# On-chip tiles of 502 floats laid out 2048 bytes apart in place of 2016

## The edit

The distance between tiles, `TILE`, was the 2008 bytes of 502 floats rounded up to 32, that is 2016 bytes; it becomes 2048. It sets the pitch of the block sums (`x_hi`, `x_lo`, `t_sb`), of the gate tiles (`u`, `e1`, `u2`, `u3`, `h21`, `h12`, `h22`, `g_lo`, `g_hi`) and the size of their regions. `Y_BYTES` was 4 x 2016 = 8064 and is now written 8 x 1024 - 4 x 32 = 8064, so the region of the weights keeps its size; the two regions behind it are asserted to begin at a multiple of 2048. `x_raw` and `y_sb` keep their pitch of 2008. Buffers behind the regions move up. No instruction, wait or transfer is added or taken away.

```diff
-        def region(name, nbytes):
+        def region(name, nbytes, aligned=None):
             start = -(-nc.sbuf_base // 32) * 32
             sb(name, [P, nbytes // 4], F32)
+            assert aligned is None or start % aligned == 0
             return lambda n, shape, dt, byte: nc.alloc_sbuf_tensor_at(n, shape, dt, offset=start + byte)
 
-        TILE = -(-TB * 4 // 32) * 32
         KB = 1024
+        TILE = 2 * KB
...
-        Y_BYTES = 4 * TILE
+        Y_BYTES = 8 * KB - 4 * 32
...
-        wo2_hi = in_w("wo2_hi", [P, 2, C], F32R, W_BYTES + 2 * TILE)
+        wo2_hi = in_w("wo2_hi", [P, 2, C], F32R, W_BYTES + 4 * KB)
...
         SET = 2 * NC * TILE
-        in_x = region("x_sets", 2 * SET)
+        in_x = region("x_sets", 2 * SET, TILE)
         x_hi = [in_x(f"x_hi{i}", [P, NC, TILE // 4], F32R, i * SET) for i in range(2)]
         x_lo = [in_x(f"x_lo{i}", [P, NC, TILE // 4], F32R, i * SET + NC * TILE) for i in range(2)]
...
-        in_t = region("tiles", 18 * TILE)
+        in_t = region("tiles", 18 * TILE, TILE)
         u = in_t("u", [P, 4, TILE // 4], F32, 0)
         e1, u2, u3, h21 = (in_t(n, [P, TB], F32, (4 + i) * TILE) for i, n in enumerate(("e1", "u2", "u3", "h21")))
         h12 = in_t("h12", [P, TB], F32, 11 * TILE)
         h22 = in_t("h22", [P, TB], F32, 17 * TILE)
         g_lo = [in_t(f"g_lo{i}", [P, TB], F32R, at * TILE) for i, at in enumerate((13, 8, 9, 10))]
         g_hi = [in_t(f"g_hi{i}", [P, TB], F32R, at * TILE) for i, at in enumerate((14, 15, 16, 12))]
```

## The computation

```python
def _attn_ref(q, k, v, tau):                      # q, k, v: (1, 6016, 256)
    qn = q / (np.linalg.norm(q, axis=1, keepdims=True) + 1e-06)
    kn = k / (np.linalg.norm(k, axis=1, keepdims=True) + 1e-06)
    s = kn.transpose(0, 2, 1) @ qn / tau
    s = s - s.max(-1, keepdims=True)
    a = np.exp(s)
    a /= a.sum(-1, keepdims=True) + 1e-09
    return v @ a

def _moe_ref(x, w_in, w_out):                     # w_in: 256x2048, w_out: 2048x256
    h = x @ w_in
    return (h * np.clip(h + 3.0, 0.0, 6.0) / 6.0) @ w_out

def _moe2_ref(x, w_in, w_out):
    r = np.maximum(x @ w_in, 0.0)
    return (r * r) @ w_out

out = moe2(moe(attn(q, k, v, tau)))
```

## The kernel as it stood

| | |
|---|---|
| time, median of 3 runs | 1060.52 us |
| profiled execution: its own time, its span | 1061.09 us, 1059.2 us |
| TensorE matmul busy | 1047.2 us (99%), 4602 matmuls |
| TensorE weight load busy | 863.7 us (82%) |
| VectorE busy | 898.5 us (85%), 1456 instructions |
| ScalarE busy | 544.6 us (51%), 924 instructions |
| GpSimd busy | 50.5 us (5%), 65 instructions |
| share of the last-ending chain | PE 88%, DVE 8%, ACT 2%, DMA 1% |
| granted TensorE clock | 1.0 of full speed throughout |

### Profiler output for the unedited kernel

One profiled execution on the slowest core, in us unless ns is written; L12 is line 12 of the kernel. 1 busy time (PEld: TensorE's weight loads), 2 busy tenths in 40 slices (PEclk: granted clock), 3 DMA queues, 4 the chain that ended last, 5 costly groups with the idle time before them and its releaser, 6 DMA issues.

```text
span 1059.2 us, 12506 instructions
## 1 busy us (share of the span) xinstructions
PE 1047.2 (99%) x4602; PEld 863.7 (82%) x4602; DVE 898.5 (85%) x1456; ACT 544.6 (51%) x924; POOL 50.5 (5%) x65
## 2 busy tenths in 40 slices
PE   9999999999999999999999999999999999999997
PEld 8878778888888888888888888888888888888886
DVE  4888998988989898898888889888888888888785
ACT  6766565656556556655555344344444334334333
POOL 3321210000000000000000000000000000000000
PEclk9999999999999999999999999999999999999999
DMA  9700020220221221224444001002002002000000
GB/s 363 271 20 20 20 89 23 102 84 39 97 90 43 78 100 49 75 78 145 143 134 150 1 4 76 0 1 78 1 1 79 1 1 79 1 1 30 10 1 39
DMA packets 30158, 69.26 MB, mean 65 GB/s; under 512 B 2961, under 2 KB 11409, under 8 KB 30097
## 3 DMA queue, kind: packets, MB, share of 16 engines
q1 hardware_dynamic: 29520, 66.89, 17.8%
q10 hardware_dynamic: 576, 1.57, 0.4%
HBM read 44.58 MB, written 23.87 MB: 65 GB/s over the span
## 4 chain that ended last, share of the span: by engine, by line
PE 88%; DVE 8%; ACT 2%; DMA 1%; SPq 0%; issue 0%; DVEq 0%
PE ps L495 29%; PE ps L494 28%; PE ps L496 28%; PE ps L479 3%; DVE g_lo L810 2%; DVE u L927 2%; DMA k_sb<-in_k 1%; DVE h L998 1%; ACT g_hi L741 1%; DVE u L996 1%; DVE w_lo L810 0%; DVE wo_lo L810 0%; DVE h L999 0%; DVE x_lo L810 0%; DVE h L961 0%; DVE u L971 0%
## 5 line engine op out<-in xcount | busy, mean ns | idle before, releaser
L741 ACT ACTIVATE g_hi<-u 128x502 fp32r<-128x502 f32 x384 | 239.5, 624 | 380.9 <-DVE u L934 192.9
L495 PE MATMUL ps<-g_lo,wo_hi 128*128 128x502 f32 x768 | 300.6, 391 | 0.0
L494 PE MATMUL ps<-g_hi,wo_hi 128*128 128x502 f32 x768 | 297.7, 388 | 1.2 <-DVE g_lo L810 1.2
L496 PE MATMUL ps<-g_hi,wo_lo 128*128 128x502 f32 x768 | 298.4, 389 | 0.0
L810 DVE TENSOR_TENSOR g_lo<-u,g_hi 128x502 fp32r<-128x502 f32 x384 | 263.5, 686 | 10.1 <-ACT g_hi L741 10.0
L494 PE MATMUL ps<-x_hi,w_hi 128*128 128x502 f32 x672 | 263.7, 392 | 4.9 <-DVE h L998 4.3
L495 PE MATMUL ps<-x_lo,w_hi 128*128 128x502 f32 x672 | 262.4, 390 | 0.0
L496 PE MATMUL ps<-x_hi,w_lo 128*128 128x502 f32 x672 | 261.6, 389 | 0.0
L494 PEld LDWEIGHTS ps<-g_hi,wo_hi 128*128 128x128 f32 x768 | 144.8, 188 | 34.0 <-DVE g_lo L810 2.5
L495 PEld LDWEIGHTS ps<-g_lo,wo_hi 128*128 128x128 f32 x768 | 144.1, 188 | 29.7
L496 PEld LDWEIGHTS ps<-g_hi,wo_lo 128*128 128x128 f32 x768 | 144.4, 188 | 28.6
(11 more groups left out here) (98 smaller groups left out, 671.5 us busy)
## 6 DMA issues: line engine op xcount, KB each, us to landing
x_raw<-in_v SPq DMA_DIRECT2D x12, 502.0 KB, 5.6
y_dram<-y_sb SPq DMA_DIRECT2D x12, 502.0 KB, 2.7
x_raw<-y_dram SPq DMA_DIRECT2D x12, 502.0 KB, 3.9
out_y<-y_sb SPq DMA_DIRECT2D x12, 502.0 KB, 2.7
q_sb<-in_q SPq DMA_DIRECT2D x10, 512.0 KB, 14.6
k_sb<-in_k SPq DMA_DIRECT2D x8, 512.0 KB, 15.4
wo_raw<-in_w_out SPq DMA_DIRECT2D x16, 256.0 KB, 2.7
w_dram<-w_hi SPq DMA_DIRECT2D x8, 448.0 KB, 4.0
```

What stands on the lines that cost most here:

```text
L494: nc.tensor.matmul(dst, w_hi, m_hi, start=first, stop=False, skip_group_check=True)
L495: nc.tensor.matmul(dst, w_hi, m_lo, start=False, stop=False, skip_group_check=True)
L496: return nc.tensor.matmul(dst, w_lo, m_hi, start=False, stop=final, skip_group_check=True)
L741: nc.scalar.activation(g_hi[i][:, :], u[:, i, 0:TB], ACT.Copy).then_inc(g_hi_ready[i], 1)
```

## Timing with the edit

The edit hardly moved the run time (-0.2%).

The changed kernel takes 1058.16 us (median of 14 runs, 1057.71 to 1059.82) against 1060.54 us before (14 runs, 1060.09 to 1061.05): 2.38 us less, ratio 0.998 with a 95% interval of 0.9973 to 0.9987. The profiled execution of after took 1059.26 us (span 1057.4 us), one of the slower of its runs.

The account below looks back on a forecast made before the run. The prediction took TensorE to bound the kernel wherever the change acts, with nothing of the matmuls' fixed part coming back: 1060.5 + 0, give or take 1 us. It predicted 1060.4 us, range 1058.6 to 1062.0.

Parts of the forecast that it names:

- TensorE bounds the kernel wherever the change acts: Step loop: its 4,320 matmuls, one each 0.2262 us, make 977 of 1060.5 us; only quicker reads or writes could act.
- the steady steps: Stretch of the step loop where TensorE issues 442 matmuls in 100 us and VectorE, busy 85.4 us, has slack.
- The fixed part of a matmul is the same at both pitches, so none comes back: TensorE matmuls: about 17 ns beyond the 502 columns' 209.2 ns, at pitch 2016 and 2048 alike; gain 0.
- A triple's start: Three TensorE matmuls in a row: triples on gate tiles and with one on block tiles both take 0.68 us.
- The count of 442 in 100 us: TensorE matmuls issued in a profiled window of the step loop, read as one each 0.2262 us.
- The 512-column matmuls: TensorE matmuls with source pitch 2048: 0.46 us a pair, 230 ns each, used to compare the pitches.
- the 4 ns that seemed to match the ten extra columns: TensorE: 230 ns for 512 columns against 226.2 for 502; ten more columns at 2.4 GHz are 4.2 ns.
- VectorE's 669 to 681 ns may be placement: VectorE, one shape: on the path only early, some 125 operations; 8 ns less or more on each moves 1 us.
- The alternatives with 1 ns a matmul, 1056 or 1065 us: Engines meeting in one memory part, 4,320 matmuls: slower 1065 us, or reversed 1056; over 0.2% slower 0.08, faster 0.11.

## Review

### Why the prediction missed a small gain

The prediction was 1060.4 us with a range from 1058.6 and 81% for no change beyond 0.2%. The kernel takes 1058.16 us, 2.38 us or 0.22% less, just outside both.

**The cause.** The places where the tiles that TensorE streams start in the memory set the pace of its 502-column matmuls. With a pitch of 2016 bytes, which gives a mixture of starts, a step of 45 matmuls took 10.233 us; with 2048, where all start alike, it takes 10.200 us: 227.4 against 226.67 ns a matmul, and 226.67 ns is exactly 544 cycles at 2.4 GHz. TensorE alone, with every other engine idle and reading zeros in the same order at the same offsets, needs 10.234 and 10.202 us. So TensorE's own work is enough for the difference, and in that work only the starts of what it streams differ. It is not VectorE or ScalarE meeting TensorE in the memory: copies by ScalarE or subtractions by VectorE beside it changed the pace by at most 0.05 ns, and moving only their tiles 32 bytes further left the kernel at 1058.08 us. It is not tiles that cross or share 2 KB blocks: with all tiles 960 bytes further, each across a boundary, the kernel took the same 1058.16 us.

The Trainium skill's page "SBUF — State Buffer", section "Operand start alignment", lets an fp32 operand start at any multiple of 4 bytes and says of this that it "is about legality, not speed". The runs here agree as far as starts at 4, 16 and 32 bytes were taken, and they give the speed for one case: with the starts alone the pace went from 223.3 to 231.1 ns a matmul.

**"TensorE bounds the kernel wherever the change acts": right in the second MLP, too simple in the first.** VectorE's busy time is 898.9 us after and 898.5 before. From 560 to 1020 us the last-ending chain is TensorE's alone. But from 95 to 536 us, the steps of the first MLP, TensorE has 89% of that chain before and 58% after, and VectorE most of the rest. Single executions differ here: in the five other layouts it was 79 or 89%. The prediction had VectorE on the path only before the steady steps.

**"The fixed part of a matmul is the same at both pitches, so none comes back": the step that failed.** It put a cost of 0 where there were 0.73 ns a matmul, 33 ns a step, 3.2 us in 96 steps. The reason was resolution. A triple's start was read to 10 ns, and the effect on a triple is 2.2 ns. Besides, 13 of the 15 triples of a step read one tile of each kind (of the high part and the low part one lies on a multiple of 64 bytes and the other 32 past one), so that two triples could agree whatever the starts cost. The count of 442 in 100 us takes in matmuls that were still running at the edges; 440 of them began there, one each 227.3 ns and not 226.2. The 512-column matmuls, which were to be the second pitch, were read from one pair, as 0.46 us or 230 ns each, while ten pairs in a row take about 231 ns a matmul; the 4 ns that seemed to match the ten extra columns was the error of these two numbers. With TensorE alone and every start at 0, 512 columns took 232.3 ns, 5.6 more than 502, so ten columns are not 4.2 ns there either. The same trace held the answer: the start of the same matmul 46 steps apart gives 10.233 us a step to well under a nanosecond, and by place in the step the intervals averaged 220 to 233 ns. That they are uneven says nothing by itself, since single intervals go from 223 to 233 ns with one start for all as well. That they keep to their place in the step is the sign that something of the operands matters: with all starts alike the averages by place were 226.5 to 226.8.

**"VectorE's 669 to 681 ns may be placement": it was not.** The same operations take 669 and 681 ns after, and 668 and 682 with their own tiles 32 bytes further.

**The alternatives with 1 ns a matmul, 1056 or 1065 us: the size was near, the mechanism wrong.** They were laid to engines meeting in one 2 KB block, and no row stood behind the 1 ns, so that its nearness to the measured 0.73 is luck. The measured cost needs no second engine, and it goes away with all tiles across 2 KB boundaries. The slower side exists as well: with all tiles 32 bytes further the kernel took 1069.91 us (10.350 us a step).

**Why 2.4 us and not 3.2.** 33 ns on each of 96 steps would be 3.2 us. The second MLP gives its full share: 46 steps in 469.20 us where they took 470.71, 1.51 us. The first does not. In the first MLP TensorE now and then waits for VectorE's `h` tile, in the steps that also prepare the second MLP's weights. The time from the start of step 3 to that of step 46 fell by 0.57 us with all tiles 960 bytes further and by 0.52 us with only the other engines' tiles moved, where 43 x 0.033 = 1.42 us would have been saved without waits; in the profiled execution of after it even rose by 0.25 us; one of its steps took 10.80 us where it had taken 10.35. In the kernel with all tiles 32 bytes further, where TensorE is slowest, all of these steps take 10.349 to 10.351 us and no wait is left. That fits with a faster TensorE that only comes to its waits earlier. That the waits make up all the rest is an inference: between profiled executions the first 90 us also differ by up to 0.5 us, and the stretch from step 94 to the end was 0.3 to 0.5 us shorter in the three kernels with the faster pace, where two steps and a little more account for less than 0.1.

**What stays open.** Why the pace depends on the starts as it does. With one start it was 544 cycles, except with a common start of 32 bytes, where it was 552 in the kernel and in four of the five stretches in which TensorE ran alone with it, and 544 in the fifth. With two starts in turn it was 536 to 548, in triples of two starts 540 to 555. It depends on what came before, and no rule was found that gives these numbers from the offsets. What was shown is that a replay of the offsets, with TensorE alone, gives the kernel's step within 4 ns.

### What to carry to other kernels

Where TensorE never waits, try a layout in which the tiles that it streams all start at the same offset of 256 bytes, and at a multiple of 64: common starts of 0 and 960 took 10.200 us a step in the kernel, and 0, 64 and 960, and pitches of 2304 and 2560, took 10.198 to 10.204 with TensorE alone. 32 bytes more a tile bought 0.22% here. A multiple of 64 alone is not enough: with gate tiles staggered by 64 bytes the kernel took 1061.13 us, against 1060.54 before the change, and nothing of the gain was left. This was seen for one shape and type, with a weight load for each matmul, and it is no rule for the best layout, since one mixture of starts was faster in the replay. A replay of the starts by TensorE alone gave the step of all six kernels that were compared within 4 ns, so layouts can be tried that way first. And to judge a pace to a part in a thousand, measure the same instruction many periods apart and look at the intervals by place in the period; a count in a short window and starts rounded to 10 ns hide it.

### What the hardware showed that was not expected

- The pace of equal 502-column matmuls that never wait goes from 223.3 to 231.1 ns with the starts of their source tiles alone (0 and 32 in turn; 64, 32, 64).
- Mixed starts can be faster than equal ones: the pair 0 and 32 took 536 cycles a matmul, and the step replayed with block tiles at 2016 and gate tiles at 2048 took 10.160 us, 40 ns less than the layout of the change. It was replayed only and not tried in the kernel.
- The same single start of 32 bytes ran at 544 cycles in one stretch with TensorE alone and at 552 in four others and in the kernel.
- The slowest of all pitches was 2176, a multiple of 128: it gave 10.374 us a step with TensorE alone.
- Equal matmuls with one start for all do not begin at equal intervals: from 223 to 233 ns at a start of 0, and in a repeating pattern of about 226, 229, 231 and 221 ns at 192, with the same mean of 226.67 ns.
